# Attention units in pairs on TensorE: scores of two units, then the value passes of the units four behind

**Profiler page.** The page is one execution under the profiler, slowest core; times in us unless marked ns, Lnnn a source line. Parts: engine busy times, 40 slices in busy tenths (PEclk is TensorE's granted clock), DMA queues, the critical chain, the costliest instruction groups (busy, mean ns, idle before and its releaser), DMA issues.

```text
span 914.6 us, 14656 instructions
## 1 busy us (share of the span) xinstructions
PE 869.6 (95%) x4497; PEld 746.6 (82%) x4497; DVE 584.1 (64%) x1150; ACT 325.4 (36%) x576; POOL 85.3 (9%) x97
## 2 busy tenths in 40 slices
PE   1799999989999999999999999999999999999997
PEld 0589889879899897888788888887888888878886
DVE  5865665766878766544676665555866654557664
ACT  2233333443544455222333342223433332233332
POOL 5322222222322200000000000000000000000000
PEclk9986776997999999999999999999999999999999
DMA  5643333453454221232222343222223333222221
GB/s 132 157 93 78 80 79 79 85 116 78 87 104 88 52 79 45 94 103 80 70 93 93 121 155 113 82 79 69 92 100 111 136 125 103 92 67 95 92 92 57
DMA packets 72951, 85.58 MB, mean 94 GB/s; under 512 B 43632, under 2 KB 43728, under 8 KB 72912
## 3 DMA queue, kind: packets, MB, share of 16 engines
q1 hardware_dynamic: 72912, 85.13, 33.3%
HBM read 69.27 MB, written 3.15 MB: 79 GB/s over the span
## 4 chain that ended last, share of the span: by engine, by line
PE 88%; DVE 5%; issue 5%; ACT 0%; DVEq 0%; POOL 0%; DMA 0%; SPq 0%; ACTq 0%; POOLq 0%
PE psum L845 13%; PE psum L963 7%; PE psum L969 7%; PE psum L964 7%; PE psum L893 5%; PE psum L981 5%; PE psum L998 5%; PE psum L982 5%; PE psum L987 5%; PE psum L999 5%; PE psum L1003 5%; PE psum L908 4%; PE psum L909 4%; PE psum L942 3%; PE psum L947 3%
## 5 line engine op out<-in xcount | busy, mean ns | idle before, releaser
L845 PEld LDWEIGHTS psum<-v_rows,p_all 128*128 128x128 f32 x1152 | 172.8, 213 | 5.6 <-issue 3.7
L845 PE MATMUL psum<-v_rows,p_all 128*128 128x65 f32 x1152 | 168.9, 288 | 0.0
L480 ACT ACTIVATE p_all<-psum 128x384 f32<-128x384 f32 x192 | 93.8, 488 | 183.7 <-PE psum L909 182.2
L631 DVE TENSOR_REDUCE m_half<-psum 128x1 f32<-128x384 f32 x192 | 100.7, 552 | 61.9 <-PE psum L893 56.5
L963 PE MATMUL psum<-qkx,wi_hi 128*128 128x512 f32 x288 | 112.5, 391 | 0.0
L964 PE MATMUL psum<-qkx,wi_lo 128*128 128x512 f32 x288 | 112.1, 389 | 0.0
L763 DVE TENSOR_TENSOR raw_a<-gated,psum 128x512 f32<-128x512 f32 x36 | 24.8, 688 | 124.5 <-ACT gated L520 124.5
L893 PE MATMUL psum<-qkx 128*128 128x384 f32 x192 | 77.4, 461 | 26.9 <-DVE m_half L631 17.3
L451 ACT ACTIVATE wo_hi<-wo_raw 128x512 fp32r<-128x512 f32 x84 | 53.1, 632 | 107.2 <-PE psum L1003 67.4
L789 DVE TENSOR_TENSOR raw_a<-gated 128x512 f32<-128x512 f32 x48 | 33.2, 692 | 71.6 <-ACT gated L542 71.6
L908 PE MATMUL psum<-qkx 128*128 128x384 f32 x192 | 78.9, 411 | 0.0
(11 more groups left out here) (113 smaller groups left out, 1385.0 us busy)
## 6 DMA issues: line engine op xcount, KB each, us to landing
wo_raw<-w_dram SPq DMA_DIRECT2D x84, 256.0 KB, 3.1
wi_raw<-w_dram SPq DMA_DIRECT2D x36, 512.0 KB, 3.6
wi_raw<-w_dram SPq DMA_DIRECT2D x48, 256.0 KB, 2.7
raw_a<-qk_dram SPq DMA_DIRECT2D x16, 384.0 KB, 4.7
raw_qk<-q_k_dram SPq DMA_DIRECT2D x16, 384.0 KB, 4.5
v_rows<-v_dram SPq DMA_DIRECT2D x16, 192.0 KB, 4.5
qkx<-rows_t SPq DMA_DIRECT2D x64, 48.0 KB, 2.1
qy<-qkx SPq DMA_DIRECT2D x16, 192.0 KB, 2.5
```

The costliest lines, as they stand in the source:

```text
L631: d.tensor_reduce(m_half[:, t // 2, t % 2:t % 2 + 1], ps_max[t % NM], AX.X, ALU.max).then_inc(max_taken, 1)
L845: last = t.matmul(ps_pv[e][:, j, 0:VW], p_all[u % NP_][:, q], v_rows[x][:, kt, :], start=(kt == 0 and j == 0), stop=False, skip_group_chec ...
```

**Starting point.**

- device time, median of 3 runs: 901.86 us (899.17 to 906.8)
- span of the profiled execution: 914.6 us
- TensorE busy (PE), weight loads (PEld): 869.6 us (95%), 746.6 us (82%)
- VectorE (DVE) busy: 584.1 us (64%)
- ScalarE (ACT) busy: 325.4 us (36%)
- GpSimd (POOL) busy: 85.3 us (9%)
- chain that ended last, by engine: PE 88%, DVE 5%, issue 5%
- value passes (L845): 168.9 us in 1152 matmul records
- score passes (L908, L909): 78.9 and 71.0 us in 192 each
- maxima passes (L893): 77.4 us in 192, idle before 26.9 us

**Reference program.**

```python
def _attn_ref(q, k, v, centroids):
    ...
    q_assign = np.argmax(np.einsum('bhsd,hcd->bhsc', q_n, c_n), axis=-1)
    k_assign = np.argmax(np.einsum('bhsd,hcd->bhsc', k_n, c_n), axis=-1)
    mask = q_assign[:, :, :, None] == k_assign[:, :, None, :]
    scores = scale * np.matmul(q, k.transpose(0, 1, 3, 2))
    scores = np.where(mask, scores, -1000000000.0)
    scores = scores - np.max(scores, axis=-1, keepdims=True)
    attn = np.exp(scores)
    attn = attn / (np.sum(attn, axis=-1, keepdims=True) + 1e-09)
    return np.matmul(attn, v).astype(np.float32)

def _moe_ref(x, w_gate, w_val, w_out, rms_g):
    rms = np.sqrt(np.mean(x * x, axis=-1, keepdims=True) + 1e-06)
    xn = x / rms * rms_g
    g = xn @ w_gate
    silu = g * (1.0 / (1.0 + np.exp(-g)))
    val = xn @ w_val
    return (silu * val @ w_out).astype(np.float32)

def _moe2_ref(x, w_in, w_out, s, b):
    h = x @ w_in
    r = np.maximum(h, 0.0)
    g = s * (r * r) + b
    return (g @ w_out).astype(np.float32)
```

**Modification.** TensorE's loop goes over units two at a time. For a pair it issues the maxima of the even unit, the scores of both units, the even unit's extra work and the value passes of the unit four behind; then the odd unit's maxima, its extra work and the value passes of the next unit four behind. LAG goes from 3 to 4. The other engines' order stays.

```diff
-    LAG = 3
+    LAG = 4
...
+            def score(h, p, x, u):
+                e, kt = divmod(u, KT)
+                wait(pe, exped, at(h, U, u - NS + 1))
+                k, q = slice(P * kt, P * kt + P), slice(HALF * e, HALF * e + HALF)
+                t.matmul(ps_scores[u % NS], kx[x][:, k], qx[x][:, q], start=True, stop=False)
+                t.matmul(ps_scores[u % NS], ky[p][:, k], qy[p][:, q], start=False, stop=True).then_inc(scored, 1)
+
+            def late_pv(h, p, x, u):
+
+                if u >= LAG and live(h):
+                    pv(h, p, x, u - LAG)
+                if u < LAG and live(h - 1):
+                    pv(h - 1, 1 - p, (x - 1) % NX, U + u - LAG)
+
             def main(h, p, x):
-                for u in range(U):
-                    e, kt = divmod(u, KT)
+                for u in range(0, U, 2):
                     maxima(h, p, x, u)
-                    maxima(h + 1, 1 - p, (x + 1) % NX, u - U)
                     if live(h):
                         if u == 0:
                             pe.wait_ge(m_in, at(h, N_M, N_M))
                             pe.wait_ge(qky_in, at(h, N_QKY, N_QKY))
-                        wait(pe, exped, at(h, U, u - NS + 1))
-                        k, q = slice(P * kt, P * kt + P), slice(HALF * e, HALF * e + HALF)
-                        t.matmul(ps_scores[u % NS], kx[x][:, k], qx[x][:, q], start=True, stop=False)
-                        t.matmul(ps_scores[u % NS], ky[p][:, k], qy[p][:, q], start=False, stop=True).then_inc(scored, 1)
+                        score(h, p, x, u)
+                        score(h, p, x, u + 1)
                     extra(h, p, x, u)
                     extra(h + 1, 1 - p, (x + 1) % NX, u - U)
-                    if u >= LAG and live(h):
-                        pv(h, p, x, u - LAG)
-                    if u < LAG and live(h - 1):
-                        pv(h - 1, 1 - p, (x - 1) % NX, U + u - LAG)
+                    late_pv(h, p, x, u)
+                    maxima(h, p, x, u + 1)
+                    extra(h, p, x, u + 1)
+                    extra(h + 1, 1 - p, (x + 1) % NX, u + 1 - U)
+                    late_pv(h, p, x, u + 1)
```

**Outcome.** The kernel now needs 4.0% more time.

| | before | after |
|---|---|---|
| device time, median | 904.33 us (899.17 to 912.05, 4 runs) | 941.23 us (933.52 to 948.93, 4 runs) |
| span of the profiled execution | 914.6 us | 937.4 us |
| value passes (L845) | 168.9 us | 169.3 us |
| TensorE's idle time ahead of the maxima (L893) | 26.9 us | 39.6 us |
| VectorE, first one-hot operation of a head (L682), sum of 16 | 14.3 us | 21.9 us |

The ratio is 1.0395, 95% interval 1.0308 to 1.0483: slower by 4%, far outside the range forecast. In the kernel after, the scores stand in lines 901 and 902 instead of 908 and 909. The one-hot operations are two VectorE operations a head that turn the differences to the best centroid (cl_d) into cluster marks for the queries (q_hot) and a penalty for the keys (k_pen).

A forecast was written before the change was run, and what follows sets the result against it. TensorE was taken to set the attention's pace (97% busy from 160 to 200 us). Three heads at half clock times 0.5 us and thirteen times 0.1 come to 3 us: 902 becomes 899 us, range 889 to 909.

The forecast's parts named there:

- The step that failed: At the sixth maximum, VectorE's reductions already hold TensorE 0.35 us; arriving earlier only lengthens that wait.
- The lag of four instead of three: Value passes: costs one more value unit behind the last head and nothing else, since six buffers hold the exponentials.
- The gain per switch: TensorE in attention: twelve switches a head become eight, 0.09 us each; 0.36 us a head at full clock, 0.1 left.
- The strongest counter-case named: Added waits on VectorE bring half-clock stretches, some 5.5 us each; two more give 910 us; chance 0.17 slower by over 1%.
- ScalarE's exponentials: In the attention, the exponentials, 0.49 us a unit, never hold TensorE.
- the transpose is waited for at full clock: Row maxima's transpose: row ready at 178.83 us; in pairs TensorE would be there at about 178.6 and wait.

The follow-up runs named there:

- the one with the hold: Kernel before (single units, lag 3) with GpSimd's two long subtractions of a head made to wait for VectorE's two one-hot operations: 870.37 us, ratio 0.9615.

**Why the prediction was wrong.**

The change makes the units pairs and raises the lag of the value passes from three units to four. The prediction was 899 us (889 to 909), no real change; measured were 941.23 against 904.33 us.

- **The main cause** is a collision of VectorE with GpSimd that the raised lag brings about in nearly every head; it makes TensorE wait and run at half clock. Raising the lag moves the last value passes of a head's first half, 0.93 us of work with their fallback pass, behind the transpose of the row maxima. VectorE's list, which hangs on that transpose, then runs about 0.35 us earlier against TensorE's maxima, and so does GpSimd behind it. GpSimd's two subtractions (1.8 us each) start 0.28 us ahead of the first of two short VectorE operations, which turn cluster distances into marks (the one-hot operations), instead of 0.08 us behind its start, and that operation, which runs beside them, takes 1.67 us instead of 0.25, the next one 1.86. The fourth maximum is reduced later, and TensorE waits 1.76 us at the sixth, where it waited 0.35. Eleven heads of the kernel after have such a wait, against four in the profile of before, and they are the heads in which both operations are held. Lag 4 alone, in single units, gave 930.94 us and pairs with lag 3 906.36 us, against 908.18 us of before in the same group of runs. With GpSimd's subtractions made to wait for the one-hot operations, the kernel after took 881.71 us; with the subtractions cut to 32 of 768 columns, 874.84 us; with the transpose put back behind the value passes, 879.98 us.
- **The step that failed.** The prediction took VectorE's times from the trace of before as fixed ("whose start VectorE sets; earlier arrival there only lengthens the wait") and saw in the earlier transpose only a wait of TensorE. It did not follow the transpose on to what it releases. "The lag of four instead of three costs one more value unit behind the last head, and nothing else" is the sentence that the runs refute: the lag alone took 930.94 us against 908.18, and the term put at nothing is an operation that grows from 0.25 to 1.67 us, a wait that grows from 0.35 to 1.76 us, and the half clock behind it. A row of before gave the warning: the second one-hot operation took 1.88 us where the first, of the same size, took 0.25.
- **The gain per switch** (four a head, 0.09 us each) was mis-sized. With the collision taken away and VectorE's reductions cut to a third of their columns, a steady head takes 16.00 us in single units and 15.95 in pairs, a gain of 0.05 us where the term had 0.36 (of which the prediction let 0.1 arrive while VectorE sets the pace). The first pass behind value passes does take 0.26 instead of 0.17 us, but two units' value passes in a row take 1.25 us against twice 0.59, which gives back 0.07. From end to end the pairs were 2.5 us faster, where sixteen times 0.36 is 5.8; their ranges of runs touch.
- **The clock.** The strongest counter-case named, more stretches at half clock that come with waits on VectorE, was right in kind but was priced at 910 us and for two stretches. In the profiles 12.6 of the 22.8 us come from the clock and 9.8 us from TensorE's idle time; between the medians, 36.9 us apart, I estimate the clock's part at 28 us. After the wait of 1.76 us that ends at 247.04 us the passes go at 1.2 GHz until about 260 us, which costs more than the wait. The stretch from 206 to 217 us that the price was taken from has another origin: it stands behind a wait of 3.81 us in the ninth head, and every kernel run here has a wait of 2.6 to 4.3 us in that head with half clock behind it.
- **What stays of the pairing.** With the collision gone in both, pairs with lag 4 took 881.71 us and single units with lag 3 870.37. A head in steady state takes 16.3 to 16.7 us against 16.0, about 4 us over all heads: TensorE stands 0.22 us at the early transpose and 0.26 us at the ninth maximum, both for VectorE. Nearly 8 us more lie in the last head, where the subtractions are not held back and meet two other short VectorE operations (1.84 and 1.76 us instead of 0.22 and 0.25): TensorE waits 1.24 us and then runs some 15 us at half clock. Single units with lag 4, with as long steady heads but without this collision, took 874.93 us; pairs with lag 3, with the wait but without the half clock, 874.60. No run took the last head's collision away by itself.
- **What was right.** No wait of a matmul seen in the profiles ends with one of ScalarE's exponentials, the transpose is waited for at full clock, and at the sixth maximum VectorE sets the time.

The best version found that leaves nothing out is neither of the two: single units, lag 3, with GpSimd's subtractions held until the one-hot operations are done, 870.37 us (867.7 to 873.63), ratio to before 0.9615 (0.9526 to 0.9704).

**What to carry to other kernels.**

When an instruction moves on the limiting engine, follow what it releases through the other engines before calling them unchanged: with several in-order engines, a third of a microsecond can decide which of two operations that can't run side by side goes first. Look at identical operations with two durations in one trace (0.25 and 1.88 us here); they can mark a contention that is settled by small differences in order, and one wait that fixes the order can be worth more than the reordering planned. A pass that costs more behind another kind of pass is not yet a saving: what the pass hid is given back when the two are taken apart.

**What the runs showed of the hardware.**

- A VectorE operation between SBUF tiles (128x192, 32-bit, one tensor and a scalar) takes 0.25 us alone and up to 1.9 us if a GpSimd subtraction of 64x768 has begun before it; it then ends about when that one ends. The size does not save it: one of 32x2 took 1.84 us instead of 0.22, and one with two tensors in SBUF (32x65) 1.74 instead of 0.28. In the first head GpSimd's memsets (2.65 and 1.38 us) did the same to the one-hot operations, 2.79 and 1.51 us, though the first memset began 0.02 us behind the operation. With VectorE further ahead GpSimd loses little: its subtraction takes 1.92 us with such an operation just ahead, against 1.82. VectorE's reductions from PSUM kept their 0.55 us and its 32x32 transposes between SBUF tiles 0.33 to 0.37 us beside the same subtractions. The page VectorE: DVE Perf Modes of the Trainium skill (Mode 2×_2P) says that an operation of one tensor in SBUF and a scalar can use both read ports, for 32-bit types too, and that PSUM has only one. The traces agree as far as the reductions go; the transposes, which also read one tensor in SBUF, show that this alone does not decide.
- TensorE fell to 1.2 GHz soon after single waits of 1.65 to 1.79 us with full work before and behind them, but not after each: in the kernel after, in 8 of 11 cases. Behind the waits that ended at 100.8, 162.3 and 295.1 us the granted clock was 1.00 for the next 7 us and more. The low stretches behind such waits lasted some 7 to 14 us there (from 247 to about 260 us, for one), and up to 23 us in the kernel before (0.51 from 61 to 85 us). What decides is not shown.
- The kernel before scattered over 27 us in 15 runs, the one with the hold over 6 us in 4. That the order of the two engines, unforced in the former, makes this scatter fits, but was not shown.
